# Fixed expert jobs of 624 rows in place of 640 in a fused attention and mixture-of-experts kernel

### What is the reference?

```python
n_tokens, d_model, n_experts, d_ff = (2304, 512, 8, 1024)

def _moe2_ref(x, w_gate, w_noise, noise, w1, w2):
    noisy_logits = x @ w_gate + np.log1p(np.exp(x @ w_noise)) * noise
    top2 = np.argpartition(-noisy_logits, 2, axis=1)[:, :2]
    ...                                   # softmax over the two: top2_w
    for e in range(E):
        for k in range(2):
            mask = top2[:, k] == e
            h = np.maximum(x[mask] @ w1[e], 0.0)
            out[mask] += top2_w[mask, k, None] * (h @ w2[e])
```

### What does the change do?

The fixed job has CAP = 624 rows. The second half streams SHORT = 240 columns, the fifth down tile has 112 rows, and the table of spare tiles counts from row 624 on; the tensors, the loads and the turning of the rows keep their sizes.

```diff
+CAP = 624
+SHORT = CAP - HA
 TILES = TE * E
-OVER_MAX = (2 * N + CH - FULL) // P + E
+OVER_MAX = (2 * N + CH - CAP) // P + E
...
+        def rows_of(t):
+            return min(P, CAP - P * t)
...
             def up(e, part, f, ks=range(KB)):
-                xh, xl, width = ((xa_hi, xa_lo, HA), (xb_hi, xb_lo, HB))[part]
+                xh, xl, width = ((xa_hi, xa_lo, HA), (xb_hi, xb_lo, SHORT))[part]
...
-                    mm = mm3(HID[n % 4][:, 0:width], w1_hi[:, k, w], w1_lo[:, k, w], xh[:, k, :], xl[:, k, :],
+                    mm = mm3(HID[n % 4][:, 0:width], w1_hi[:, k, w], w1_lo[:, k, w], xh[:, k, 0:width], xl[:, k, 0:width],
...
             def down(e, t):
+                p = rows_of(t)
...
-                    mm = mm3(YC[n % 2][:, :], hh[:, k, o:o + P], hl[:, k, o:o + P], w2_hi[:, k, :], w2_lo[:, k, :],
+                    mm = mm3(YC[n % 2][0:p, :], hh[:, k, o:o + p], hl[:, k, o:o + p], w2_hi[:, k, :], w2_lo[:, k, :],
...
             def relu(e, part, f):
-                hi, width = ((ha_hi, HA), (hb_hi, HB))[part]
+                hi, width = ((ha_hi, HA), (hb_hi, SHORT))[part]
...
-                act.activation(hi[:, f, :], HID[n % 4][:, 0:width], ACT.Relu).then_inc(ht_hi_ready, 1)
+                act.activation(hi[:, f, 0:width], HID[n % 4][:, 0:width], ACT.Relu).then_inc(ht_hi_ready, 1)
...
             def y_weigh(e, t):
-                act.activation(y_out[n % 3][:, :], bank[4 + n % 2][:, :], ACT.Copy, scale=wtab[:, n:n + 1]
+                p = rows_of(t)
+                act.activation(y_out[n % 3][0:p, :], bank[4 + n % 2][0:p, :], ACT.Copy, scale=wtab[0:p, n:n + 1]
...
             def relu_rest(e, part, f):
-                hi, lo, width = ((ha_hi, ha_lo, HA), (hb_hi, hb_lo, HB))[part]
+                hi, lo, width = ((ha_hi, ha_lo, HA), (hb_hi, hb_lo, SHORT))[part]
...
             def over_tiles():
-                link(dve.tensor_scalar(cnt_i[:, :], cnt[:, :], float(P - 1), None, ALU.add))
+                link(dve.tensor_scalar(cnt_i[:, :], cnt[:, :], float(CAP), float(P - 1 - CAP), ALU.max, ALU.add))
                 link(dve.tensor_scalar(til_i[:, :], cnt_i[:, :], 7, None, ALU.logical_shift_right))
-                link(dve.tensor_scalar(til[:, :], til_i[:, :], float(TE), float(-TE), ALU.max, ALU.add))
+                link(dve.tensor_copy(til[:, :], til_i[:, :]))
...
             # gpsimd, for each tile n
+                p = rows_of(n % TE)
                 pool.indirect_dma_start(
-                    out, bass.IndirectOffsetOnAxis(ap=idx[:, n:n + 1], axis=0), y_out[n % 3][:, :], None,
+                    out, bass.IndirectOffsetOnAxis(ap=idx[0:p, n:n + 1], axis=0), y_out[n % 3][0:p, :], None,
```

More of the change, by code:

```diff
@@ L1213, in relu_rest @@
                 n = 2 * EB * e + EB * part + f
-                hi, lo, width = ((ha_hi, ha_lo, HA), (hb_hi, hb_lo, HB))[part]
+                hi, lo, width = ((ha_hi, ha_lo, HA), (hb_hi, hb_lo, SHORT))[part]
                 dve.wait_ge(ht_hi_ready, n + 1)
-                dve.scalar_tensor_tensor(out=lo[:, f, :], in0=HID[n % 4][:, 0:width], scalar=0.0,
-                                         in1=hi[:, f, :].bitcast(F32), op0=ALU.max, op1=ALU.subtract
+                dve.scalar_tensor_tensor(out=lo[:, f, 0:width], in0=HID[n % 4][:, 0:width], scalar=0.0,
+                                         in1=hi[:, f, 0:width].bitcast(F32), op0=ALU.max, op1=ALU.subtract
                                          ).then_inc(ht_lo_ready, 1)
@@ L1343, in over_rows @@
                 dve.tensor_copy(tab[:, :, T_EXP], etab[:, :])
-                link(dve.tensor_scalar(start[:, :], etab[:, :], float(REGION), float(FULL), ALU.mult, ALU.add))
+                link(dve.tensor_scalar(start[:, :], etab[:, :], float(REGION), float(CAP), ALU.mult, ALU.add))
                 dve.scalar_tensor_tensor(out=tab[:, :, T_ROW], in0=since[:, :], scalar=float(P), in1=start[:, :],
```

### What did one profiled run look like?

One profiled execution on the slowest core, in us unless ns is written; L12 is line 12 of the kernel. 1 busy time (PEld: TensorE's weight loads), 2 busy tenths in 40 slices (PEclk: granted clock), 3 DMA queues, 4 the chain that ended last, 5 costly groups with the idle time before them and its releaser, 6 DMA issues.

```text
span 1014.4 us, 15342 instructions
## 1 busy us (share of the span) xinstructions
PE 991.9 (98%) x6108; PEld 915.7 (90%) x6108; DVE 393.6 (39%) x956; ACT 333.7 (33%) x572; POOL 182.0 (18%) x162
## 2 busy tenths in 40 slices
PE   6999999999999999999999999999999999999995
PEld 5888989999998998998998999899898989898994
DVE  4455331411410420330334566627272645536320
ACT  1332332521512512511423443434243434343320
POOL 2765440010020020020020311110102021111202
PEclk9999999999999999999999999999999999999998
DMA  8986389520020020020028178274635546351403
GB/s 292 346 264 194 131 264 282 191 85 1 0 94 0 0 94 0 0 94 0 1 71 272 65 136 239 62 206 96 197 66 141 129 114 156 104 135 22 115 12 42
DMA packets 75081, 119.50 MB, mean 118 GB/s; under 512 B 14160, under 2 KB 43216, under 8 KB 73872
## 3 DMA queue, kind: packets, MB, share of 16 engines
q1 hardware_dynamic: 60160, 79.23, 25.6%
q0 software_dynamic: 12560, 35.55, 15.0%
q10 hardware_dynamic: 2304, 3.93, 1.0%
HBM read 89.78 MB, written 41.59 MB: 130 GB/s over the span
## 4 chain that ended last, share of the span: by engine, by line
PE 96%; SPq 1%; DMA 1%; issue 0%; POOLq 0%; ACT 0%; DVE 0%; ACTq 0%
PE bank L525 30%; PE bank L527 29%; PE bank L526 29%; PE bank L537 1%; PE bank L603 1%; PE bank L573 1%; PE bank L582 1%; DMA kv_in<-vn 1%; PE bank L558 1%; PE bank L595 1%; PE bank L575 1%; DMA result<-y_out,idx 0%; SPq L386 0%; SPq L378 0%; SPq L380 0%
## 5 line engine op out<-in xcount | busy, mean ns | idle before, releaser
L525 PE MATMUL bank<-x_hi,w_sb 128*128 128x384 f32 x576 | 195.4, 339 | 0.2 <-DVE x_lo L1034 0.2
L527 PE MATMUL bank<-x_hi,w_sb 128*128 128x384 f32 x576 | 192.7, 335 | 0.0
L526 PE MATMUL bank<-x_lo,w_sb 128*128 128x384 f32 x576 | 192.6, 334 | 0.0
L1476 POOL DMA_INDIRECT result<-y_out,idx x40 | 65.3, 1631 | 362.8 <-ACT y_out L944 244.4
L1034 DVE TENSOR_TENSOR h_raw<-bank,sig 128x384 f32<-128x384 f32 x64 | 35.7, 558 | 241.3 <-PE bank L527 241.3
L1460 POOL DMA_INDIRECT rows_scratch<-yt,slot_i x36 | 38.6, 1072 | 396.1 <-DVE slot_i L1142 386.9
L525 PEld LDWEIGHTS bank<-x_hi,w_sb 128*128 128x128 f32 x576 | 108.2, 188 | 1.2 <-issue 0.3
L526 PEld LDWEIGHTS bank<-x_lo,w_sb 128*128 128x128 f32 x576 | 108.2, 188 | 0.2
L527 PEld LDWEIGHTS bank<-x_hi,w_sb 128*128 128x128 f32 x576 | 108.1, 188 | 0.0
L525 PE MATMUL bank<-wo_hi,h_hi 128*128 128x512 f32 x216 | 86.5, 400 | 0.0
L525 PE MATMUL bank<-xa_hi,w_hi 128*128 128x384 f32 x256 | 85.8, 335 | 0.0
(11 more groups left out here) (156 smaller groups left out, 1794.1 us busy)
## 6 DMA issues: line engine op xcount, KB each, us to landing
w_in<-w SPq DMA_DIRECT2D x8, 2048.0 KB, 9.3
w_raw<-w SPq DMA_DIRECT2D x32, 512.0 KB, 7.4
rows_scratch<-pads POOLq DMA_DIRECT2D x8, 1290.0 KB, 26.4
xa_in<-rows_scratch SPq DMA_DIRECT2D x32, 192.0 KB, 6.7
result<-zeros POOLq DMA_DIRECT2D x1, 4864.0 KB, 51.6
qk_in<-qT SPq DMA_DIRECT2D x16, 288.0 KB, 3.6
qk_in<-kT SPq DMA_DIRECT2D x16, 288.0 KB, 4.5
kv_in<-kn SPq DMA_DIRECT2D x16, 256.0 KB, 4.8
```

The source lines that it names most:

```text
L525: pe.matmul(o, a_hi, b_hi, start=first, stop=False)
L526: pe.matmul(o, a_hi, b_lo, start=False, stop=False)
L527: return pe.matmul(o, a_lo, b_hi, start=False, stop=last)
L1476: pool.indirect_dma_start(out, bass.IndirectOffsetOnAxis(ap=idx[:, n:n + 1], axis=0), y_out[n % 3][:, :], None, compute_op=ALU.add,).then_ ...
```

### How long did it take before?

| what | value |
| --- | --- |
| median of 3 runs | 1016.32 us (1015.77 to 1018.06) |
| the profiled execution: its time, its span | 1016.23 us, 1014.4 us |
| PE busy | 991.9 us, 98% of the span |
| DVE, ACT, POOL busy | 393.6 us (39%), 333.7 us (33%), 182.0 us (18%) |
| mean granted clock of TensorE | 0.996 of full speed |
| matmuls of the up projection, 384 and 256 columns | 256 of each of the three kinds, mean 334 to 335 ns and 283 ns |

### What did the forecast say?

The prediction took TensorE, with matmuls back to back on the chain that ended last, to set the time. 16 columns x 0.42 ns x 768 matmuls = 5.1 us; 1016.3 - 5.1 = 1011.2 us, range 1009.8 to 1016.0.

### Did it help?

Run time went down by 0.5%.

| what | before | after |
| --- | --- | --- |
| median of 5 runs | 1016.32 us (1015.77 to 1018.06) | 1010.95 us (1010.33 to 1012.00) |
| span of the profiled execution | 1014.4 us | 1008.5 us |
| PE busy | 991.9 us | 987.1 us |
| granted clock of TensorE | 0.996 | 0.995 |

The ratio is 0.995, with a 95% interval of 0.9938 to 0.9962: the change makes the kernel 5.4 us faster by the medians.

What follows compares the result with a forecast made beforehand.

Steps and rivals of the forecast that it cites:

- this term: Second half of the up projection: 16 columns fewer in 768 matmuls at 0.42 ns a column, 5.1 us, all on the chain.
- the 13 ns beside the columns: Up matmuls of 256 columns: 0.107 us of streaming plus 0.013 us that does not depend on width.
- The fifth down tile: Down projection: 24 matmuls keep 512 columns, the stationary side shrinks to 112, loaded beside the stream; nothing comes off.
- The other parts: ReLU on ScalarE, its remainder on VectorE and the scatter: a little shorter, off the chain but for the last tile.
- The floor of the weight load: Up matmuls: a possible floor between 0.113 and 0.120 us loses up to all the gain, time near 1016; no separate chance.
- the 0.1133 us that the sum needed: Second-half up matmuls: distance between starts at 240 columns on the line of 0.42 ns a column plus the width-independent part.
- Slow rate below 256 columns: Up matmuls at 240 columns: plain float32 rate gives about 1330 us, four times the fast rate about 1245; slower overall 0.25.
- Spare tiles: Expert with 625 to 640 rows: a spare tile loading both weights, serial after the end, 30 to 40 us by estimate.

### Why was the prediction right?

**The main cause.** The kernel became 5.4 us faster because each of the 768 up matmuls of the experts' second halves streams 16 columns less, and TensorE runs them back to back on the chain that sets the end. They came every 0.1199 us with 256 columns and come every 0.1120 us with 240; 768 x 7.9 ns = 6.1 us. With only the streamed width put back to 256 the kernel took the time of before (1016.71 against 1016.96 us, ratio 1.0001, 0.999 to 1.0013); with only the shorter stream it took 1009.92 us (ratio 0.9932, 0.9915 to 0.9948).

**The size of this term.** The prediction took 0.42 ns a column from the paces at 256 and 384 columns (0.120 and 0.173 us), so 16 columns were 6.7 ns and 5.1 us in all. Two widths always lie on a line; the trace had a third that bears it out, 512 columns every 0.2265 us. It was 7.9 ns and 6.1 us. The step that was a little off is the assumption that the 13 ns beside the columns don't depend on the width: at 240 columns they are 12 ns, and 10 ns where the stationary operand was narrowed to 96 columns as well.

**The fifth down tile.** The prediction gave the smaller stationary side of each expert's fifth tile nothing, because the 24 matmuls still stream 512 columns and the load runs beside them. It cost 0.4 to 0.5 us: its matmuls come every 0.2287 to 0.2291 us with 112 stationary columns and every 0.2265 us with 128, also in the run in which everything but the shorter stream was kept. The two misses, 1.0 us too little for the stream and 0.45 us left out here, have opposite signs, and it is luck that the sum comes nearer than its larger term: 6.1 - 0.45 = 5.6 us by the paces, 5.4 us by the medians, 5.1 us forecast.

**The other parts.** That the shorter ReLU, its remainder and the scatter of 112 rows lie off the chain held: the run with all of them and the old stream took 1016.71 us against 1016.96 us of before.

**The floor of the weight load.** The prediction held it possible that the load of the stationary operand has a floor between 0.113 and 0.120 us, which would eat the gain. The floor exists and lies just below: with 192 and 128 streamed columns in place of 240 the pace stayed at 0.1114 and 0.1111 us and the time at 1009.95 and 1011.31 us. It is the load: at 128 streamed columns, 96 stationary columns in place of 128 took the pace from 0.1111 to 0.0847 us and the time to 990.23 us; and with 128 of each the first matmul of a stage, where the loads had still come 0.17 us apart, was followed by the next after 0.06 us, the later ones after 0.11 us. Nothing in the rows of before told where this floor lies. That it is at 0.111 us, under the 0.1133 us that the sum needed, was luck for the forecast. So the change takes nearly all that a narrower stream can give here; 48 further columns brought 0.6 ns a matmul, 0.5 us in all.

**Slow rate below 256 columns.** The strongest way to the other side was that rounded float32 falls to the rate of plain float32 (about 2.2 ns a column) below 256 columns, and the kernel to 1245 us or more. It doesn't: 240 columns take 0.1120 us, and 128 columns with 96 stationary ones at most 0.0847 us. The rate of plain float32 was worked out from eight records of the attention in 0.98 us; they are four products of 128, 128, 128 and 64 columns, recorded twice each.

**Spare tiles.** An expert with 625 to 640 rows would have needed a spare tile behind the end. None ran: the profile has the 6108 matmuls of before, and the last matmul of the last expert starts at 997.57 us, with only the weighing and the scatter after it. That holds for these inputs alone, and the 30 to 40 us that the prediction put on such a tile were not measured.

**What stays open.** The step between 256 and 240 columns is larger than the line through 256, 384 and 512 columns gives, by 1 ns with 128 stationary columns and by 3 ns with 96. Which part of it is the width of the stream and which the width of the load wasn't tried; 256 streamed columns with 96 stationary ones would tell. Nor is it known why 112 stationary columns slow a stream of 512: the load and the output tile became narrower together.

### What carries over to other kernels?

Where TensorE runs back to back, price a narrower stream by the distance between starts at two widths, not by the length of a matmul; then ask for the pace at which the stationary operand loads, since below it no column taken from the stream brings anything. Here this limit is met near 240 streamed columns for 128 stationary ones, so more time comes off only with fewer matmuls or narrower stationary operands. Trim the stream alone and leave the stationary tile at its full 128 columns: cutting it to 112 cost 2.2 to 2.6 ns a matmul and brought nothing.

### What did the runs show of the hardware?

- The least distance between two matmuls that each load 128 stationary columns of rounded float32 was 0.1111 to 0.1115 us at 192 and at 128 streamed columns (in the seven experts after the first); with 96 stationary columns it was 0.0847 us. The 32 columns are 26.4 ns, 0.83 ns a column, at a granted clock of 1.00 over these stages.
- The Trainium skill, "TensorE: Matmul & The Clock Gate", section "LDWEIGHTS (loading the stationary operand)", gives the number of columns divided by 1.2 as the nanoseconds of a load. The slope measured here agrees (0.83 ns a column). By that rule the loads are 107 and 80 ns by estimate, and the distances measured lie 4 to 5 ns above them.
- Rounded float32 shows no slow rate under 256 streamed columns: 0.1100 us at 240 columns and at most 0.0847 us at 128, both with 96 stationary columns; with 128 of them a single step of 0.06 us at 128 columns, at the start of a stage, where the loads don't yet follow one another closely.
- A narrower stationary operand slowed the stream that hides its load: 512 streamed columns every 0.2265 us with 128 stationary columns, every 0.2287 to 0.2291 us with 112.
- The Trainium skill, "TensorE: Matmul & The Clock Gate", section "Back-to-back issue gap", gives about 131 ns between sustained matmuls at 512 columns. The traces here don't agree for rounded float32, and the measurement decides: 226.5 ns at 512 columns, 173 ns at 384.
